# Linear attention with two expert layers on one core: the heads of odd pairs change lanes in y

**Trace summary.** The page is one execution under the profiler, slowest core; times in us unless marked ns, Lnnn a source line. Parts: engine busy times, 40 slices in busy tenths (PEclk is TensorE's granted clock), DMA queues, the critical chain, the costliest instruction groups (busy, mean ns, idle before and its releaser), DMA issues.

```text
span 943.7 us, 21489 instructions
## 1 busy us (share of the span) xinstructions
PE 907.4 (96%) x9312; PEld 707.5 (75%) x9312; DVE 407.6 (43%) x534; ACT 264.7 (28%) x449; POOL 301.2 (32%) x296
## 2 busy tenths in 40 slices
PE   5999898999999999999999997999999999999997
PEld 4555676777777777777777775787888888888885
DVE  3253646464636553645465545662223222322221
ACT  2334232332233222322233223322222222222212
POOL 5342655465546554555465422320000000000000
PEclk9999999999999999999999999999999999999999
DMA  9575332232123312331221014210010202020000
GB/s 304 183 239 199 125 106 85 67 112 81 61 66 108 104 48 65 103 106 61 63 86 48 3 38 151 84 34 34 2 66 1 67 1 67 1 68 1 34 1 33
DMA packets 26094, 73.29 MB, mean 78 GB/s; under 512 B 3921, under 2 KB 7697, under 8 KB 24657
## 3 DMA queue, kind: packets, MB, share of 16 engines
q1 hardware_dynamic: 26000, 71.92, 24.1%
HBM read 59.72 MB, written 11.01 MB: 75 GB/s over the span
## 4 chain that ended last, share of the span: by engine, by line
PE 82%; DMA 5%; DVE 5%; SPq 3%; ACT 2%; issue 2%; ACTq 0%; DVEq 0%
PE bank L256 14%; PE bank L258 12%; PE bank L257 12%; PE more_score_banks L256 7%; PE more_score_banks L258 6%; PE more_score_banks L257 6%; PE score_banks L498 5%; PE bank L520 4%; PE score_banks L256 4%; PE score_banks L258 3%; PE score_banks L257 3%; PE bank L555 3%; PE bank L571 2%; SPq L357 2%; DVE g L757 1%
## 5 line engine op out<-in xcount | busy, mean ns | idle before, releaser
L856 POOL TENSOR_TENSOR g_lo<-g,g_hi 128x512 fp32r<-128x512 f32 x96 | 124.2, 1294 | 242.9 <-ACT g_hi L952 242.8
L952 ACT CAST g_hi<-g 128x512 fp32r<-128x512 f32 x96 | 59.6, 621 | 322.0 <-DVE g L759 313.0
L757 DVE TENSOR_SCALAR g<-bank,alpha_sb 128x512 f32<-128x512 f32 x96 | 71.9, 749 | 150.6 <-PE bank L258 150.3
L256 PE MATMUL bank<-x_hi,w_in_hi 128*128 128x512 f32 x288 | 120.6, 419 | 12.2 <-DVE g L759 10.9
L813 POOL TENSOR_TENSOR k_decayed<-k_decayed,products 112x512 f32<-112x512 f32 x72 | 98.3, 1365 | 68.9 <-PE score_banks L498 60.9
L796 DVE TENSOR_TENSOR ab<-a_sb,bank 128x512 f32<-128x512 f32 x48 | 33.1, 689 | 191.4 <-ACT a_sb L1016 191.4
L257 PE MATMUL bank<-x_lo,w_in_hi 128*128 128x512 f32 x288 | 113.6, 394 | 0.0
L258 PE MATMUL bank<-x_hi,w_in_lo 128*128 128x512 f32 x288 | 113.3, 393 | 0.0
L677 DVE TENSOR_TENSOR q<-q,products 112x512 f32<-112x512 f32 x72 | 70.4, 977 | 49.5 <-PE score_banks L498 42.2
L256 PE MATMUL more_score_banks<-g_hi,w_out_hi 128*128 128x512 f32 x192 | 80.1, 417 | 0.0
L1016 ACT COPY a_sb<-score_banks 128x512 f32<-128x512 f32 x48 | 28.2, 587 | 184.9 <-PE bank L258 184.9
(11 more groups left out here) (95 smaller groups left out, 1594.8 us busy)
## 6 DMA issues: line engine op xcount, KB each, us to landing
k_and_decay<-k_and_decay_columns SPq DMA_DIRECT2D x12, 896.0 KB, 5.7
v_sets_sb<-v_sets SPq DMA_DIRECT2D x12, 768.0 KB, 4.6
v_sets_sb<-v_sets SPq DMA_DIRECT2D x12, 576.0 KB, 3.8
q<-q_columns SPq DMA_DIRECT2D x12, 448.0 KB, 3.9
v_rows_sb<-v_rows SPq DMA_DIRECT2D x12, 384.0 KB, 3.2
first_mlp_out<-x_out SPq DMA_DIRECT2D x18, 256.0 KB, 2.5
x_lo<-first_mlp_out SPq DMA_DIRECT2D x6, 768.0 KB, 4.9
out<-out_sb SPq DMA_DIRECT2D x18, 256.0 KB, 2.2
```

The lines of the kernel that those rows point to most:

```text
L256: pe.matmul(o, w[0], x[0], start=first, stop=False)
L757: dve.tensor_scalar(t, h_bank[:, :], 0.0, alpha_sb[:, f:f + 1], ALU.min, ALU.mult).then_inc(s_neg, 1)
L856: pool.tensor_tensor(g_lo[n % RING][:, :], g[n % 2][:, :], g_hi[n % RING][:, :].bitcast(F32), ALU.subtract).then_inc(s_glo, 1)
L952: act.copy(g_hi[n % RING][:, :], g[n % 2][:, :]).then_inc(s_ghi, 1)
```

**Old kernel.**

- time, median of 3 runs: 949.67 us (946.7, 949.67, 5002.41)
- the profiled execution: time, span: 945.85 us, 943.7 us
- granted TensorE clock, mean: 0.998 of full speed
- TensorE matmuls busy: 907.4 us, 96% of the span
- VectorE, ScalarE, GpSimd busy: 43%, 28%, 32%
- the chain that ended last, by engine: PE 82%, DMA 5%, DVE 5%
- line 520 on that chain; line 555: 4%; 3%

**Task.**

```python
for t in range(S):
    state = alpha[:, :, t, :, None] * state + np.einsum('bhd,bhe->bhde', k[:, :, t], v[:, :, t])
    y[:, :, t] = np.einsum('bhd,bhde->bhe', q[:, :, t], state)
x = y.transpose(0, 2, 1, 3).reshape(B * S, H * D)
h = x @ w_in
x = (np.maximum(h, 0.0) + alpha * np.minimum(h, 0.0)) @ w_out
out = ((x @ w1) * (x @ w2) @ w3) @ w_out2
```

**Change tried.** Where y is written, the output lane of head h in the odd pairs (par = 1) becomes the other one. In a round of four matmuls (n and par, each 0 or 1, with h = par ^ n) the operands' halves are these, in program order:

| | before, (row half, column half) | after |
|---|---|---|
| line 520, scores times v | (0,0) (1,1) (0,1) (1,0) | (0,0) (1,0) (0,1) (1,1) |
| line 555, queries times state | (0,0) (1,1) (1,1) (0,0) | (0,0) (1,0) (1,1) (0,1) |

The bank of each matmul, par, stays. The order of the features in x follows, by an order of the rows of w_in that is made before the launch.

```diff
-    mm = pe.matmul(halves(l, y_bank[par][lane(h), cols(c2)], 1), vsets[steps, l, h, c2, :],
+    mm = pe.matmul(halves(l, y_bank[par][lane(h ^ par), cols(c2)], 1), vsets[steps, l, h, c2, :],
                    score_tile(l)[steps, h, c2, :], start=(l == 0 and c2 == 0), stop=False,
                    skip_group_check=True)
...
-    mm = pe.matmul(y_bank[par][lane(h), cols(2 * a2 + c)], held[lane(h), 2 * a2 + par, :],
+    mm = pe.matmul(y_bank[par][lane(h ^ par), cols(2 * a2 + c)], held[lane(h), 2 * a2 + par, :],
                    qb[u % 2][lane(h), cols(block_of(2 * a2 + par, c))],
                    start=False, stop=True, skip_group_check=True)
...
-    feature[n, LANE * h:LANE * h + HD] = (2 * n + h) * HD + np.arange(HD)
-    feature[n, LANE * h + HD:LANE * (h + 1)] = (2 * DK + h) * HD + X3 * n + np.arange(X3)
+    feature[n, LANE * h:LANE * h + HD] = (2 * n + (h ^ n % 2)) * HD + np.arange(HD)
+    feature[n, LANE * h + HD:LANE * (h + 1)] = (2 * DK + 1 - h) * HD + X3 * n + np.arange(X3)
```

**After the run.** Change in run time: -1.2%.

The changed kernel takes 937.21 us (median of 4 runs, 936.27 to 938.98); the kernel before 948.18 us (median of 4, of which one of 5002.41 us is left out of the ratio). The ratio is 0.9881, 95% interval [0.9852, 0.9911]. The median of before counts the run of 5002.41 us (the middle of the other three is 946.7 us); in 19 later runs of the same kernel it was 948.2 us, so that the change saves about 11 us. The profiled execution has a span of 935.1 us, 8.6 us less than the 943.7 us of before.

The account below looks back on a forecast made before the run. The prediction took TensorE's order of work to bound the kernel from about 100 to 550 us. 20 blocks x 0.45 = 9.0 us, less about 1 us for waits, leaves 8 us off 947 us: 939 us, range 934 to 946 us.

Parts of the forecast that it names:

- The prediction's mechanism: From about 100 to 550 us TensorE's order of work sets the time, so what it saves there comes off the end.
- The price: Line 555, queries times state: a block falls from 1.01 to 0.56 us, saving 0.45 us, 9.0 us over 20 blocks.
- Scores times v at no cost: Line 520: neighbours now share a column lane, the order line 498 already has at 0.51 us; priced at nothing.
- The way to slower: Line 520's new order does not overlap: 84 blocks at 1.01 us add 38 us; slower by over 2%: 0.05.
- the opening: Up to about 100 us: 4 of line 555's 24 blocks, counted as saving nothing because TensorE waits for others there.
- what the waits take back: TensorE's waits for VectorE's g, 10.9 us in all: about 1 us of the 9.0 us saved goes back into them.
- a start of 947 us: Time before, counted from two undisturbed times, 946.7 and 945.85 us, and set below the median of 949.67 us.

**Why the prediction was right.**

The main cause: a block of queries times state, 16 matmuls of 128 columns in rounds of four, used two of TensorE's four quarters (a quarter is one half of its rows by one half of its columns) and now uses all four, and holds the engine for 0.59 us in place of 1.01 us. Its matmuls start in groups 0.109 us apart, two at a time before and four at a time after, so that a block has four such groups fewer. The prediction's mechanism was that TensorE works in program order and sets the end, so that what a block saves comes off the time. The 24 blocks are 0.43 us of busy time shorter each, 10.2 us in all (25.8 us to 15.6 us). Measured were 948.18 us before and 937.21 us after, ratio 0.9881 [0.9852, 0.9911]; the forecast was 939 us.

- **It is queries times state, and not the other place that the change touches.** With its new output lanes alone the kernel took 938.87 us; with those of scores times v alone 948.42 us, a ratio of 1.0 [0.9981, 1.002].
- **It is the number of quarters, and not the order of the matmuls.** With the old two quarters, but alternating, so that no two neighbours share one, the block stayed at 1.01 us and the kernel took 948.6 us. With scores times v put on two quarters, its block went from 0.56 us to 1.00 us and the kernel took 975.96 us (one run).
- **The price was read from a neighbour.** The prediction took the new price of a block from one that streams as many columns over four quarters, 0.56 us, so that a block would save 0.45 us. The block came out at 0.59 us. In the stretch with 20 of the blocks the line's busy time fell by 8.6 us, 0.43 us each, and the stretch by 8.93 us; 9.0 us were forecast for them.
- **Scores times v at no cost.** The prediction held that sharing a column half with the neighbour costs nothing, since the scores (line 498) already ran in that order at 0.51 us a block. Its busy time stayed at 48.4 us.
- **The way to slower was priced too high.** Scores times v at 1.01 us a block was to add 38 us. The run that put it at 1.00 us took 27.8 us longer than before: of its 36.5 us more busy time the rest was taken up elsewhere, 2.6 us of it in shorter waits for g.
- **Wrong: the opening.** The four blocks in the first 100 us were counted as worth nothing, because TensorE waits for others there. The first block of the expert layer came 2.15 us earlier, but 0.92 us of that lead was there before the first of the four blocks, 0.61 us of it already at the first matmul, whose input came sooner. The four blocks brought the other 1.23 us, of the 1.7 us that they are shorter. With queries times state changed alone the lead grew over the same blocks from 0.23 us (36.81 us for 37.04 us) to 1.77 us (86.59 us for 88.36 us), 1.54 us. These are single profiles.
- **Not borne out: what the waits take back.** About 1 us was to go into longer waits for VectorE's g. They were 10.9 us before and 10.7 us after. In the other runs they were 8.2 to 9.2 us, so that a change of 1 us could not be told from their scatter.
- **Not foreseen: the clock.** In the profile after, 2.48 us were lost between 86 and 121 us, at a granted clock of 0.80 and 0.86 of full speed, behind a wait of 3.04 us for the masked scores. The profile before has none of it, and its 945.85 us lie 2.4 us below the median of 948.2 us in 19 later runs; so the two profiles differ by only 8.6 us, and the times by about 11 us. It does not need the shorter blocks: with queries times state on its two old quarters the clock fell behind the same wait as well, as the last section shows.
- **In part luck: how near 939 us came.** The sum was 8 us off a start of 947 us. The gain was about 3 us larger (the opening and the 1 us for the waits account for most of that), and the start of 947 us was 1.2 us below the same 948.2 us. From 948.2 us the same sum gives 940 us, within the range of 934 to 946 us; the mechanism does not hang on it.

The Trainium skill, "TensorEngine Tiling (Array Packing)", section "Available Configurations", lists four tiles for a tiling of 64x64; the runs agree, 0.56 to 0.59 us a block with four in use against 1.00 to 1.01 us with two. The same page, "Gotcha 1: PSUM Pressure", says that different row tiles cannot access the same PSUM bank simultaneously. By that rule queries times state would not have sped up in full, since both row halves write into each of its two banks within a round (bank 0 from quarters (0,0) and (1,1)). The block fell to 0.59 us all the same, close to the 0.56 us of scores times v, where each bank takes its results from one row half: to different column halves of a bank no such cost is seen here. Two row halves that write to the same column half of one bank were not run.

**What to carry to other kernels.**

For matmuls that fit a quarter of TensorE, write down the row half (where the operands lie) and the column half (where the output lies) of each in program order: blocks whose rounds touch only the diagonal took 1.01 and 1.00 us here, and 0.59 and 0.56 us where their rounds touch all four (matmuls of 128 and of 64 columns). Moving an output to the other lane, with the order of rows in the next weights changed to match, cost nothing that could be measured where the block already used all four quarters (ratio 1.0 [0.9981, 1.002]). The mean duration of one matmul does not show how many quarters work at a time (274 and 278 ns here); the distance from the start of a block to that of the next work does. To price such a change, look for a block of the same kernel that streams as many columns over the quarters wanted.

**What was not expected of the hardware.**

The granted clock falls behind a short wait in most of these profiles, but not in all. Each of the six kernels idles for 2.60 to 3.23 us between 93 and 103 us until VectorE has masked the scores. The first profile of before kept a clock of 1.00 through it; in the five others the clock fell near that wait. With the new lanes in queries times state alone the 32 matmuls behind the wait took 1.11 us where they took 0.69 us before. With scores times v changed alone they took 1.13 us, and with queries times state merely reordered the same; both keep queries times state on two quarters. The timeline of TensorE with scores times v changed alone:

```profile
100.92 1.13 PE L498 MATMUL score_banks<-q,k_decayed 48*64 48x64 f32 x32 [3.04 <-DVE scores L687]
```

and of the reordered kernel:

```profile
102.71 1.13 PE L498 MATMUL score_banks<-q,k_decayed 48*64 48x64 f32 x32 [3.23 <-DVE scores L687]
```

The granted clock from 100 to 110 us was 0.83 and 0.66 in these two. From the start of those 32 matmuls to the start of the next 32 of the scores, TensorE took 5.75 us in the profile of before, and 6.85 to 8.27 us in the four other profiles with the same blocks in between (all but the one with scores times v on two quarters). So 1.1 to 2.5 us of a profile's time hang on the clock at this one place, up to a quarter of the gain studied here. The profile of before is the exception: its mean granted clock was 0.998, and 19 later runs of the same kernel had 0.989 to 0.996. What decides whether the clock falls stays open.
